# Stores of y from ScalarE, two buffers for k, and a new order of k-v products and state scan in a chunked linear attention

**Profile.** One profiled execution on the slowest core, in us unless ns is written; L12 is line 12 of the kernel. 1 busy time (PEld: TensorE's weight loads), 2 busy tenths in 40 slices (PEclk: granted clock), 3 DMA queues, 4 the chain that ended last, 5 costly groups with the idle time before them and its releaser, 6 DMA issues.

```text
span 789.4 us, 16107 instructions
## 1 busy us (share of the span) xinstructions
PE 772.7 (98%) x5403; PEld 723.4 (92%) x5403; DVE 688.0 (87%) x1252; ACT 563.3 (71%) x1139; POOL 309.2 (39%) x406
## 2 busy tenths in 40 slices
PE   8999999899999999999999999999999999999998
PEld 6788787798899999999999999999999999999988
DVE  7999999799998898889888988898889888988853
ACT  4555556588887786778777877787778777877643
POOL 5999998122223232323232323232323233323311
PEclk9999999899999999999999999999999999999999
DMA  9999998200100000000001000100010000000000
GB/s 213 230 261 250 249 256 222 61 1 1 31 1 1 23 29 11 1 28 23 10 0 37 13 10 0 40 10 10 1 39 10 10 8 2 11 11 12 1 20 31
DMA packets 93558, 42.96 MB, mean 54 GB/s; under 512 B 80648, under 2 KB 90448, under 8 KB 93520
## 3 DMA queue, kind: packets, MB, share of 16 engines
q1 hardware_dynamic: 88128, 28.77, 15.4%
q0 software_dynamic: 4592, 13.58, 5.9%
q10 hardware_dynamic: 800, 0.15, 0.1%
HBM read 33.04 MB, written 9.44 MB: 54 GB/s over the span
## 4 chain that ended last, share of the span: by engine, by line
PE 76%; DVE 15%; ACT 4%; issue 2%; DMA 1%; DVEq 0%; POOL 0%; SPq 0%; ACTq 0%; POOLq 0%
PE acc_ps L1223 22%; PE h_ps L1196 21%; PE y_ps L1179 12%; PE z_ps L1241 11%; DVE chunks_bp L553 3%; PE z_ps L1251 2%; DVE chunks_att L666 2%; PE chunks_y L427 2%; DVE work L1528 2%; DVE rec L1520 1%; PE chunks_ring L345 1%; DVE den L1516 1%; DVE chunks_rec L640 1%; DVE chunks_err L637 1%; ACT rec L1274 1%
## 5 line engine op out<-in xcount | busy, mean ns | idle before, releaser
L1402 POOL TENSOR_TENSOR g_lo<-work,g_hi 128x384 fp32r<-128x384 f32 x128 | 131.5, 1028 | 381.2 <-ACT g_hi L1346 380.6
L1196 PE MATMUL h_ps<-x,w 128*128 (+1 forms) x1134 | 223.0, 340 | 3.1 <-DVE work L1430 2.0
L1223 PE MATMUL acc_ps<-g_hi,w 128*128 128x384 f32 x768 | 218.3, 338 | 0.0
L1196 PEld LDWEIGHTS h_ps<-x,w 128*128 128x128 f32 x1134 | 199.0, 188 | 9.2 <-DVE work L1430 6.0
L1223 PEld LDWEIGHTS acc_ps<-g_hi,w 128*128 128x128 f32 x768 | 141.2, 188 | 0.3 <-POOL g_lo L1402 0.3
L1223 PE MATMUL acc_ps<-g_lo,w 128*128 128x384 f32 x384 | 129.6, 338 | 0.0
L1325 ACT ACTIVATE h<-h_ps 128x384 f32<-128x384 f32 x126 | 60.8, 482 | 91.3 <-PE h_ps L1196 91.3
L1423 DVE SCALAR_TENSOR_TENSOR den<-h,ncoef,den 128x384 f32<-128x384 f32 x128 | 78.5, 614 | 34.9 <-ACT den L1327 33.5
L1179 PE MATMUL y_ps<-w,lnT 128*128 128x384 f32 x528 | 100.0, 338 | 0.0
L1241 PE MATMUL z_ps<-w,x 128*128 128x512 f32 x396 | 99.1, 395 | 0.0
L1179 PEld LDWEIGHTS y_ps<-w,lnT 128*128 128x128 f32 x528 | 93.6, 188 | 1.9
(11 more groups left out here) (168 smaller groups left out, 1101.6 us busy)
## 6 DMA issues: line engine op xcount, KB each, us to landing
chunks_kin<-in_k_dram SPq DMA_DIRECT2D x32, 144.0 KB, 3.9
chunks_vin<-in_v_dram SPq DMA_DIRECT2D x16, 288.0 KB, 5.1
wstage<-in_moe_w_in_dram POOLq DMA_DIRECT2D x9, 512.0 KB, 5.1
attention_out<-solu SPq DMA_DIRECT2D x64, 72.0 KB, 2.7
out_dram<-ysb SPq DMA_DIRECT2D x24, 192.0 KB, 1.8
work<-in_alpha_dram SPq DMA_DIRECT2D x30, 144.0 KB, 4.3
chunks_qin<-in_q_dram POOLq DMA_DIRECT2D x28, 144.0 KB, 4.9
x<-attention_out SPq DMA_DIRECT2D x7, 576.0 KB, 3.8
```

The source lines that it names most:

```text
L1196: mm = nc.tensor.matmul(h_ps[:, s % 2, 0:TT], w1[:, wz, kc, s * P:(s + 1) * P], xs[:, xz, kc, :], start=(n == 0), stop=(n == 3 * KC - 1))
L1223: mm = nc.tensor.matmul(acc_ps[:, dc, 0:TT], w2[:, wz, f, dc * P:(dc + 1) * P], rhs, start=(f == 0 and n == 0), stop=(f == FC1 - 1 and n = ...
L1402: nc.gpsimd.tensor_tensor(g_lo[:, 1 - o, :], gate[:, 1 - o, :], g_hi[:, 1 - o, :].bitcast(F32), ALU.subtract).then_inc(glo_done, 1)
```

**Timings so far.**

| what | us |
|---|---|
| median of 3 runs | 788.52 |
| the profiled execution's own time, and its span | 791.46, 789.4 |
| attention, up to the copy of the last y | about 0 to 151.4 of the span |
| start of a pair's running products (L553) | 61.0, 69.32, 77.64; pair 15: 127.59 |
| share of DMA engines busy from 60 to 135 us | mostly 90% or more |
| SyncE in the loop: end of alpha's issues to start of the stores' | 70.48 to 71.07 |
| load of the first x issued (L93); ScalarE starts on it (L540) | 130.09; 135.83 |
| GpSimd's last weight operation (L969) ends | 138.6 |
| VectorE ends the low parts of x (L613); TensorE starts on x | 139.95; 140.09 |

**Computes.**

```python
# q, k, v, alpha: (4, 8, 768, 48), float32; alpha in 0.8 .. 1.0
for t in range(S):
    state = alpha[:, :, t, :, None] * state + np.einsum('bhd,bhe->bhde', k[:, :, t], v[:, :, t])
    y[:, :, t] = np.einsum('bhd,bhde->bhe', q[:, :, t], state)
x = y.transpose(0, 2, 1, 3).reshape(3072, 384)
# then two gated layers, 384 -> 2048 -> 384 (rational function) and 384 -> 1024 -> 384 (SoLU, layer norm)
```

**Modification.** ScalarE issues the stores of y, right behind its copy of y, for all but the last two pairs. The range check of alpha (an Exp into `junk` with a sum) moves on ScalarE from the head of the iteration to between Ln and the Exp of the reciprocal. `err` is written into `kp`'s room, and the room so freed is a second buffer for k, which is loaded one iteration earlier. On TensorE the k-v products stand ahead of the second scores, and on VectorE the state scan ahead of the second mask.

```diff
-        err = sb("err", [P, S])
+        kins = [kin, sb("kin2", [P, NC, ROWS])]
@@ sync
-            if stage1(n):
+            if stage1(n + 1):
                 wait_alone(sp, k_turned, n, carrier)
-                load_heads(kin[:], k, n, k_loaded)
-            if stage1(n + 1):
+                load_heads(kins[1 - o][:], k, n + 1, k_loaded[1 - o])
                 wait_alone(sp, a_turned, n * 2, carrier)
                 wait_alone(sp, range_seen, n, carrier)
                 load_heads(ain[:, 1 - o], alpha, n + 1, a_loaded[1 - o])
             if i_is(n, NPAIR - 1):
                 wait_alone(sp, att_stored, (NPAIR - 3) * 64, carrier)
-            if not isinstance(n, int) or n >= 2:
-                wait_alone(sp, y_copied, n - 1, carrier)
-                store(n - 2)
+            if i_is(n, NPAIR):
+                sp.wait_ge(y_copied, NPAIR - 1)
+                store(nc.sync, NPAIR - 2)
@@ tensor
-            pe.wait_ge(att_ready, n * 2 - 1)
-            attention_products(p, range(4, NC))
             pe.wait_ge(ktok_ready, n)
...
             mm.then_inc(m_done, 1)
+            pe.wait_ge(att_ready, n * 2 - 1)
+            attention_products(p, range(4, NC))
@@ scalar
-            if stage1(n):
-
-                act.wait_ge(a_loaded[o], (i + 1) * 32)
-                act.wait_ge(range_seen, n)
-                nc.scalar.activation(junk[:, 0:NC * ROWS], ain[:, o].rearrange("p c d -> p (c d)"), ACT.Exp,
-                                     scale=STEEP, accum_out=seen[:, 1, bass.ds(n, 1)]).then_inc(range_seen, 1)
             act.wait_ge(kt_turned, n)
...
                 nc.scalar.activation(rec[0:ROWS, :], bp[0:ROWS, :], ACT.Ln).then_inc(ln_done, 1)
+                act.wait_ge(a_loaded[o], (i + 1) * 32)
+                act.wait_ge(range_seen, n)
+                nc.scalar.activation(junk[:, 0:NC * ROWS], ain[:, o].rearrange("p c d -> p (c d)"), ACT.Exp,
+                                     scale=STEEP, accum_out=seen[:, 1, bass.ds(n, 1)]).then_inc(range_seen, 1)
...
             if not i_is(n, NPAIR):
                 copy_y(act, n)
+            if not i_is(n, NPAIR - 1) and not i_is(n, NPAIR):
+                wait_alone(act, y_copied, n, carrier)
+                store(nc.scalar, n - 1)
@@ vector
-            dve.wait_ge(att_done, n * 2)
-            mask(4, NC)
-            if i_is(n, NPAIR):
-                judge()
             dve.wait_ge(m_done, n)
             dve.wait_ge(bstep_ready, n)
             nc.vector.tensor_tensor_scan(
                 st[0:ROWS].rearrange("p e c -> p (e c)"), y[0:ROWS, 1, 0:D * NC],
                 bstep[0:ROWS, p].rearrange("p e c -> p (e c)"), 0.0, ALU.add, ALU.mult).then_inc(st_ready, 1)
+            dve.wait_ge(att_done, n * 2)
+            mask(4, NC)
+            if i_is(n, NPAIR):
+                judge()
             if stage1(n):
 
                 dve.wait_ge(rec0_ready, n + 1)
-                nc.vector.tensor_tensor(halves(err[0:ROWS, :]), halves(bp[0:ROWS, :]), turn_aq[0:ROWS, :, 0:HS],
+                dve.wait_ge(kt_turned, n)
+                dve.wait_ge(att_done, n * 2)
+                nc.vector.tensor_tensor(halves(kp[0:ROWS, :]), halves(bp[0:ROWS, :]), turn_aq[0:ROWS, :, 0:HS],
                                         ALU.mult).then_inc(err_done, 1)
```

More of the change, by code:

```diff
@@ L161, in attention_by_chunks @@
         q_fetched = [sem(f"q_fetched{j}") for j in range(2)]
-        k_loaded = sem("k_loaded")
+        k_loaded = [sem(f"k_loaded{j}") for j in range(2)]
         v_loaded = [sem(f"v_loaded{j}") for j in range(2)]
@@ L240, in first_alpha, with store @@
             ).then_inc(done, 16)
+    def store(queue, m):
+        for z in range(2):
+            for j in range(2):
+                queue.dma_start(
+                    scratch[bass.ds(m // PPB * 2 + z, 1), bass.ds(m % PPB * (2 * D) + j * D, D), :].rearrange("o d t -> (o d) t"),
+                    yout[y_row(j, z):y_row(j, z) + D, z * HS:(z + 1) * HS],
+                ).then_inc(att_stored, 16)
     def sync(sp):
@@ L254, in load_v @@
             ).then_inc(v_loaded[o], 16)
[L256 to L262, removed]
         def first():
             first_alpha(nc.sync, 0)
-            load_heads(kin[:], k, 0, k_loaded)
+            load_heads(kins[0][:], k, 0, k_loaded[0])
             load_heads(qin[:, 0], q, 0, q_loaded[0])
@@ L271, in first @@
             load_v(0, 0)
+            load_heads(kins[1][:], k, 1, k_loaded[1])
         def body(n, o, i):
-            if stage1(n):
+            if stage1(n + 1):
                 wait_alone(sp, k_turned, n, carrier)
-                load_heads(kin[:], k, n, k_loaded)
-            if stage1(n + 1):
+                load_heads(kins[1 - o][:], k, n + 1, k_loaded[1 - o])
                 wait_alone(sp, a_turned, n * 2, carrier)
@@ L298, in sync @@
         sp.wait_ge(y_copied, NPAIR)
-        store(NPAIR - 1)
+        store(nc.sync, NPAIR - 1)
     def gpsimd(pool):
@@ L317, in gpsimd @@
         nc.gpsimd.memset(seen[:], 0.0).then_inc(setup, 1)
-        nc.gpsimd.memset(kin[:, :, D:HB], 1.0).then_inc(setup, 1)
+        nc.gpsimd.memset(kins[0][:, :, D:HB], 1.0).then_inc(setup, 1)
         nc.gpsimd.memset(qin[:, :, :, D:HB], 1.0).then_inc(setup, 1)
@@ L322, in gpsimd @@
         nc.gpsimd.memset(ones[:], 1.0).then_inc(setup, 1)
-        pool.wait_ge(setup, 10)
+        nc.gpsimd.memset(kins[1][:, :, D:HB], 1.0).then_inc(setup, 1)
+        pool.wait_ge(setup, 11)
         nc.gpsimd.dma_start(att[0:g_rows, 0, 0, :], over.g_ln.rearrange("(c p) -> c p", p=P)).then_inc(g_loaded, 16)
@@ L381, in first @@
             keep_busy(4)
-            pe.wait_ge(k_loaded, 32)
-            turn(kin[:], turn_k, k_turned)
+            pe.wait_ge(k_loaded[0], 32)
+            turn(kins[0][:], turn_k, k_turned)
             keep_busy(4)
@@ L434, in body @@
             if stage1(n):
-                pe.wait_ge(k_loaded, n * 32 + 32)
-                turn(kin[:], turn_k, k_turned)
+                pe.wait_ge(k_loaded[o], (i + 1) * 32)
+                turn(kins[o][:], turn_k, k_turned)
             for c in range(CPH):
@@ L529, in body @@
                 if i_is(n, NPAIR - 1):
-                    act.wait_ge(k_loaded, NPAIR * 32)
+                    act.wait_ge(k_loaded[1], NPAIR * 16)
                     act.wait_ge(qsq_seen, 1)
-                    nc.scalar.activation(junk[:, 0:NC * ROWS], kin[:].rearrange("p c d -> p (c d)"), ACT.Square,
+                    nc.scalar.activation(junk[:, 0:NC * ROWS], kins[1][:].rearrange("p c d -> p (c d)"), ACT.Square,
                                          accum_out=seen[:, 3, 1:2]).then_inc(ksq_seen, 1)
@@ L543, in body @@
                 copy_y(act, n)
+            if not i_is(n, NPAIR - 1) and not i_is(n, NPAIR):
+                wait_alone(act, y_copied, n, carrier)
+                store(nc.scalar, n - 1)
         first_alpha(nc.scalar, 1)
         act.preload_act_table_set("natural_log_exp_and_others")
-        act.wait_ge(setup, 11)
+        act.wait_ge(setup, 12)
         act.wait_ge(y_cleared, 1)
@@ L562, in error @@
             cols = slice(z * HS, (z + 1) * HS)
-            return nc.vector.tensor_tensor(err[0:ROWS, cols], bp[0:ROWS, cols], turn_aq[0:ROWS, z, 0:HS], ALU.mult)
+            return nc.vector.tensor_tensor(kp[0:ROWS, cols], bp[0:ROWS, cols], turn_aq[0:ROWS, z, 0:HS], ALU.mult)
         def reciprocal(z):
             cols = slice(z * HS, (z + 1) * HS)
-            return nc.vector.scalar_tensor_tensor(out=rec[0:ROWS, cols], in0=err[0:ROWS, cols], scalar=2.0,
+            return nc.vector.scalar_tensor_tensor(out=rec[0:ROWS, cols], in0=kp[0:ROWS, cols], scalar=2.0,
                                                   in1=turn_aq[0:ROWS, z, 0:HS], op0=ALU.subtract, op1=ALU.mult)
@@ L633, in body @@
                 bstep[0:ROWS, p].rearrange("p e c -> p (e c)"), 0.0, ALU.add, ALU.mult).then_inc(st_ready, 1)
+            dve.wait_ge(att_done, n * 2)
+            mask(4, NC)
+            if i_is(n, NPAIR):
+                judge()
             if stage1(n):
                 dve.wait_ge(rec0_ready, n + 1)
-                nc.vector.tensor_tensor(halves(err[0:ROWS, :]), halves(bp[0:ROWS, :]), turn_aq[0:ROWS, :, 0:HS],
+                dve.wait_ge(kt_turned, n)
+                dve.wait_ge(att_done, n * 2)
+                nc.vector.tensor_tensor(halves(kp[0:ROWS, :]), halves(bp[0:ROWS, :]), turn_aq[0:ROWS, :, 0:HS],
                                         ALU.mult).then_inc(err_done, 1)
                 dve.wait_ge(err_done, n + 1)
-                nc.vector.scalar_tensor_tensor(out=halves(rec[0:ROWS, :]), in0=halves(err[0:ROWS, :]), scalar=2.0,
+                nc.vector.scalar_tensor_tensor(out=halves(rec[0:ROWS, :]), in0=halves(kp[0:ROWS, :]), scalar=2.0,
                                                in1=turn_aq[0:ROWS, :, 0:HS], op0=ALU.subtract, op1=ALU.mult).then_inc(rec_done, 1)
@@ L671, in vector @@
         nc.vector.memset(y[HB // 2:HB, 1, D * NC:HS], 0.0).then_inc(y_cleared, 1)
-        dve.wait_ge(setup, 11)
```

(1 more changed line is left out.)

**Estimate beforehand.** VectorE was taken to set the attention pair of 8.32 us, with TensorE almost as full. 788.5 us plus 9 us for longer pairs plus 1.5 us for the late x gave 799 us, range 791 to 804.

**After the run.** The kernel now needs 1.9% more time.

| | before | after |
|---|---|---|
| median, us | 788.91 (788.18 to 793.23, 6 runs) | 804.01 (802.83 to 809.9, 6 runs) |
| ratio | | 1.0194, 95% interval 1.0165 to 1.0223 |
| span of the profiled execution, us | 789.4 | 803.9 |
| start of the running products of pairs 1 and 15 (counted from 0) | 11.04, 127.59 | 11.15, 143.87 |
| mean distance of two pairs | 8.33 | 9.48 |

A forecast was written before the change was run, and what follows sets the result against it.

The forecast's parts named there:

- the stores' place: ScalarE between copy of y and ktok: four issues, 2.03 us, after some 0.6 us of arithmetic, end about 0.5 us too late.
- The step that failed: Attention pairs: each estimated at 9.0 to 9.2 us, some 0.75 us more, over 12 or 13 pairs, 9 us.
- a late Exp: ScalarE before err: the range check ahead of Exp makes VectorE wait, 0.28 us a pair.
- The new order of TensorE's products: Attention pairs: reordering the k-v products and state scan can close only small gaps, about 0.2 us of a pair.
- The count: Attention: the longer pair was counted over 12 or 13 pairs.
- The range check between Ln and Exp: ScalarE: an Exp of 0.75 us ahead of the Exp that err waits for, costing 0.28 us a pair.
- The late load of x: Pair 15: range check gates next layer's x load, starting some 2.5 us later, perhaps 1.5 us on the path.
- The k buffer: Loads of k: the second buffer removes a wait that ends nothing, as no row shows TensorE waiting for k.
- The strongest way to the other side: Attention: ScalarE runs ahead once stores leave SyncE, Exp is not late, closed gaps of 0.2 us a pair give 785.5 us.

**Why the prediction was wrong by 5 us.**

The forecast was 799 us, 791 to 804, a slowdown of 10.5 us; measured were 804.01 us and 15.1 us. The direction was right, and so was the stores' place as the largest term; the size of a pair and the way by which the delay reaches it were not.

**The main cause.** ScalarE's issuing of the four stores makes the attention slower. Moved back to SyncE, it leaves a slowdown of 0.5% instead of 1.9%; put alone into the kernel before, it costs 1.8%. ScalarE issues the stores between its copy of y and ktok, its copy of the turned kp (k over the running products), which TensorE's k-v products read. The copy of y (0.9 us), 0.4 us of address arithmetic, the issues (1.9 to 2.7 us) and the loop's end hold ScalarE for 3.4 to 4.1 us there (4.5 in one pair), and from ktok TensorE needs 5.79 us to the next copy of y. These two make the pair, 9.2 to 9.9 us in place of the 8.33 us that VectorE had set. Idle copies of 2.3 us in the stores' place gave 8.83 us pairs, the sum of their own two stretches (3.05 and 5.78 us), and in the trace after the copy of y never waited for a store to land: it is ScalarE's time and no effect of the DMA queue.

**The step that failed.** It was "I estimate a pair at 9.0 to 9.2 us, some 0.75 us more, over 12 or 13 pairs: 9 us". A pair grew by 1.16 us, and 14 pairs by 16.2 us. The forecast's own terms put the end of the issues 1.1 us behind the old start of ktok (70.0 + 0.6 + 2.03 = 72.63 against 71.54), but it took some 0.6 us of this off again, since y would be copied earlier against the longer pair, and then added 0.28 us for a late Exp. In a ring nothing comes off: ktok to the next copy of y takes about as long as before (5.79 us, before 5.97), so a late ktok makes the next copy late by nearly as much. The stretch from the copy of y to ktok grew from some 2.4 us to 3.7 in the mean, and that, less the 0.2 us behind ktok, is the pair's growth. Four terms were mis-sized:

- The new order of TensorE's products, the largest. The forecast said that it "can close only small gaps, about 0.2 us of a pair". That holds while VectorE sets the pair: alone, it gave pairs of 8.24 and 8.31 us. But when the ring sets it, the second scores, 0.65 us, stand behind ktok in the ring, where before they were made while TensorE would have waited. With the old order put back, ktok to the copy of y took 5.15 us, the mean pair was 9.18 us, which is the forecast's, and the slowdown 1.1% instead of 1.9%.
- The loop's end. Every second pair ScalarE spends 0.48 us instead of 0.11 between the last issue and ktok. Before the change this lay in its idle time, where no row showed it.
- The clock. One pair took 11.44 us: TensorE had stood idle for 1.81 us, its clock fell to 1.2 GHz, and from ktok to the next copy of y it was 7.31 us instead of 5.79.
- The count. ScalarE stores in 14 pairs, not 12 or 13.

**The range check between Ln and Exp.** The forecast charged 0.28 us a pair to it, read off pair 15. With the stores on SyncE VectorE waited 0.34 us before err, in pairs of 8.63 us; with the check moved alone the kernel was 0.3% slower. But the forecast added it to the stores, and the two don't add: in the ring err is not what comes last. Moved together with the stores into the kernel before, the check brought the slowdown from 1.8% down to 1.1%. With the stores on ScalarE the late check is even the better place: put back to the head, between stores and ktok, it made the kernel 3.6% slower than before, a part of it by a lower clock.

**The late load of x.** The forecast put 1.5 us on it. The load did start later, 5.26 us after the last running products instead of 2.50 (149.13 - 143.87, 130.09 - 127.59), but its data came after 3.9 us instead of 5.7:

```profile
149.13 0.37 SPq L93 DMA_DIRECT2D work<-attention_out  x1
...
153.03 1.35 ACT L539 ACTIVATE x<-work 128x384 fp32r<-128x384 f32 x3 [1.85 <-DMA work<-attention_out]
...
156.50 2.10 PE L101 MATMUL h_ps<-x,w 128*128 128x384 f32 x9
```

TensorE began on x 12.63 us after the last running products, 12.50 before: 0.13 us in place of 1.5. And it did not wait for x any more, as its row has no bracket, while before it had waited 1.86 us for VectorE's low parts of x. Of that wait the load was not the only cause: one of VectorE's three operations on x took 2.55 us there and the other two 0.55, while a GpSimd operation on the weights ran until 138.59 us; after, all three took 0.55 us. That GpSimd held the slow one up is likely, not shown. After, TensorE's last wait was one of 2.17 us for kp, behind an Exp for which VectorE had waited 1.38 us: with the range check and another operation ahead of it, the Exp of pair 15 was late. From 140 to 150 us the other engines' loads were nearly over (73 GB/s against 175 GB/s from 130 to 140 us before), which is a likely reason for the faster load, not a shown one.

**The end.** The stretch from x to the last copy of y was 7.8 us instead of 10.5, which the forecast did not have. Before, the granted clock was 0.50 from 142 to 148 us, behind an idle stretch of TensorE, and nine products of x took 3.25 us in it; after, it fell earlier, to 0.50 from 154 to 156 us, was at 1.00 again from 158 us, and the same nine products took 1.84 us. This gave back 2.5 us of the 16.2.

**The k buffer** ends no wait, as forecast: alone, its ratio was 0.9995 (0.9970 to 1.0021). But it is not free of effect: in its profiled execution TensorE waited up to 1.8 us for alpha and v, which now load behind the next pair's k.

**The strongest way to the other side**, that ScalarE would run ahead and the closed gaps give 785.5 us, did not come about: the Exp was late even with the stores back on SyncE. And with the stores on SyncE and the range check at the head, where the gaps did close, the pairs of 8.23 and 8.31 us did not make the kernel faster (ratio 1.0039); some loads then came late, and most executions were slower than the profiled one.

**What to carry to other kernels.**

An engine that idles almost half of the time (ScalarE was busy for 4.5 us of a pair's 8.32) is not free to issue DMAs: ask what it must do next, and who comes back to it. Here the stores stood between the last operation of one pair and the first of the next, and closed a ring through two engines; two issues fitted, four did not. Sum the ring with everything on it: waits, address arithmetic, the loop's end and the wake-ups (here 0.2 us each between two engines), which no busy time shows. And judge a new order of the instructions against the limit that holds after the whole change: what closes a gap under one limit lengthened the ring under the other.

**What the runs showed of the hardware.**

- An issue of a 72 KB store held ScalarE's queue for 0.48 us (four in 1.91 to 2.07 us), at times 0.68 (2.73 us), the same as on SyncE. The Trainium skill says in "DMA: Bandwidth & Descriptors", "Issuing engines are not separate DMA queues", that issuing from several engines saves only the time it takes to start a DMA, usually small relative to the DMA itself. Here taking that time off SyncE gained nothing and put it on ScalarE, which cost 1.4%. One issue, 0.48 us, is indeed small beside the 3.3 us from its start to its landing, but the four together, 1.91 us, are not small beside a pair of 8.33 us.
- The end of a loop of two pairs costs ScalarE 0.37 us more than going on inside it (0.48 against 0.11 us from the last issue to ktok), and the arithmetic of the four stores' addresses, with the wait, 0.4 us before the first issue.
- TensorE's clock fell to half of 2.4 GHz behind a wait of 1.81 us in an otherwise busy stretch, not behind one of 1.45 us (91.56 us of the same trace). In the kernel with the range check between stores and ktok, whose waits were mostly 2.0 to 2.9 us, it fell again and again up to 113 us and not at all from 124 to 164 us, so the length of a wait alone does not tell. That kernel ran at 0.983 of full clock over the whole span and was 3.6% slower; its pairs at full clock took 10.0 to 10.3 us, those with the clock lowered up to 13.4 us.
- Steady pairs alternated between 8.23 and 8.31 us once VectorE had no gap left, and still nothing was gained: with the DMA engines at 90% and more, in the profiled execution single loads came late by about a microsecond instead. That this is the next limit is argued from the waits, and was not tried by itself.
